# Fused attention and two feed-forward layers: five score banks in the first batch, the first projection's weights brought in two chunks a pair and rounded on ScalarE

**Profiler page.** The page is one execution under the profiler, slowest core; times in us unless marked ns, Lnnn a source line. Parts: engine busy times, 40 slices in busy tenths (PEclk is TensorE's granted clock), DMA queues, the critical chain, the costliest instruction groups (busy, mean ns, idle before and its releaser), DMA issues.

```text
span 1094.0 us, 14468 instructions
## 1 busy us (share of the span) xinstructions
PE 1022.6 (93%) x5328; PEld 825.8 (75%) x5328; DVE 562.2 (51%) x1197; ACT 443.1 (41%) x915; POOL 254.6 (23%) x189
## 2 busy tenths in 40 slices
PE   3776888899999999989999998999999999999998
PEld 2554665677777778888888886888888888888897
DVE  6776544566666650016478767533443343443443
ACT  4574444466656644435456655321211211121111
POOL 6365564544434402400012211021000000000000
PEclk9888888899999999999999999999999999999999
DMA  5323344433444114634255533010100000010010
GB/s 179 105 85 105 114 140 152 132 114 114 154 139 141 66 49 139 199 107 126 59 164 154 165 103 108 25 54 20 39 1 1 18 22 1 1 39 1 1 39 20
DMA packets 49125, 92.70 MB, mean 85 GB/s; under 512 B 5536, under 2 KB 13728, under 8 KB 49056
## 3 DMA queue, kind: packets, MB, share of 16 engines
q1 hardware_dynamic: 49056, 91.78, 26.4%
HBM read 68.17 MB, written 23.59 MB: 84 GB/s over the span
## 4 chain that ended last, share of the span: by engine, by line
PE 76%; POOL 6%; DMA 6%; DVE 5%; ACT 3%; issue 2%; SPq 1%; ACTq 0%; POOLq 0%
PE psum L1040 18%; PE psum L1021 18%; PE psum L168 15%; PE psum L1018 14%; DMA h_in<-spill 3%; DMA w_in_stage<-in_w_in 3%; PE psum L711 2%; PE psum L701 2%; PE psum L760 2%; PE psum L753 2%; PE psum L694 1%; POOL q_hl L401 1%; POOL wa_lo L409 1%; DVE low L612 1%; POOL k_lo L390 1%
## 5 line engine op out<-in xcount | busy, mean ns | idle before, releaser
L929 ACT ACTIVATE g_hi<-h_in 128x512 fp32r<-128x512 f32 (+1 forms) x160 | 93.7, 586 | 341.4 <-PE psum L1021 266.8
L934 DVE TENSOR_TENSOR g_lo<-h_in,g_hi 128x512 fp32r<-128x512 f32 (+1 forms) x160 | 103.8, 649 | 153.3 <-ACT g_hi L929 153.0
L457 ACT ACTIVATE psum<-psum,low 128x128 f32<-128x128 f32 (+1 forms) x144 | 76.0, 528 | 136.1 <-DVE low L612 135.3
L168 PE MATMUL psum<-x_hi,wa_hi 128*128 128x512 f32 (+1 forms) x320 | 124.8, 390 | 4.5 <-ACT stage L140 4.5
L168 PE MATMUL psum<-x_lo,wa_hi 128*128 128x512 f32 (+1 forms) x320 | 127.5, 398 | 0.0
L1018 PE MATMUL psum<-g_hi,wb_hi 128*128 128x512 f32 (+1 forms) x320 | 118.8, 371 | 6.0 <-DVE g_lo L934 5.6
L168 PE MATMUL psum<-x_hi,wa_lo 128*128 128x512 f32 (+1 forms) x320 | 121.9, 381 | 0.0
L1018 PE MATMUL psum<-g_lo,wb_hi 128*128 128x512 f32 (+1 forms) x320 | 117.8, 368 | 0.0
L1018 PE MATMUL psum<-g_hi,wb_lo 128*128 128x512 f32 (+1 forms) x320 | 117.8, 368 | 0.0
L1040 PE MATMUL psum<-x_hi,wa_lo 128*128 128x512 f32 (+1 forms) x320 | 117.7, 368 | 0.0
L1040 PE MATMUL psum<-x_lo,wa_hi 128*128 128x512 f32 (+1 forms) x320 | 117.7, 368 | 0.0
(11 more groups left out here) (99 smaller groups left out, 1887.6 us busy)
## 6 DMA issues: line engine op xcount, KB each, us to landing
spill<-stage SPq DMA_DIRECT2D x64, 256.0 KB, 3.3
h_in<-spill SPq DMA_DIRECT2D x64, 256.0 KB, 2.7
q_raw<-in_qT SPq DMA_DIRECT2D x15, 640.0 KB, 4.1
k_raw<-in_kT SPq DMA_DIRECT2D x15, 576.0 KB, 4.2
w_stage<-in_w_out SPq DMA_DIRECT2D x32, 256.0 KB, 2.9
q_nat<-in_q_nat SPq DMA_DIRECT2D x16, 320.0 KB, 4.0
v_nat<-in_v_nat SPq DMA_DIRECT2D x16, 320.0 KB, 4.5
w_in_stage<-in_w_in SPq DMA_DIRECT2D x16, 256.0 KB, 5.0
```

What stands on the lines that cost most here:

```text
L168: mm = pe.matmul(hid1(n), w[:, f, c * P:c * P + P], x[:, c, at:at + t], start=step == 0, stop=step == STEPS - 1)
L457: act.activation(exp_tile(p, i), score(i), ACT.Exp, bias=low[:, i:i + 1], accum_out=total[:, i:i + 1]).then_inc(s_exp, 1)
L929: act.activation(g_hi[:, n % G_RING, 0:t], h_in[:, n % H_RING, 0:t], ACT.Copy).then_inc(s_ghi, 1)
L934: dve.tensor_tensor(g_lo[:, n % G_RING, 0:t], h_in[:, n % H_RING, 0:t], g_hi[:, n % G_RING, 0:t].bitcast(F32), ALU.subtract).then_inc(s_gl ...
```

**Old kernel.**

- median of 3 runs: 1096.89 us
- profiled execution: 1095.84 us, span 1094.0 us
- busy: PE, DVE, ACT, POOL: 1022.6, 562.2, 443.1, 254.6 us
- PE busy in 0 to 45, 45 to 90, 90 to 135, 135 to 180, 180 to 240 us: 24.43, 32.09, 34.92, 39.94, 51.48 us
- PE busy in 240 to 300 us: 59.99 us
- granted TensorE clock in 0 to 240 us: 0.85 to 0.93 by stretch; 1.00 from 240 us on

**Computes.**

```python
scores = scale * q @ k.T            # causal mask, row maximum taken off, exp, divided by the sum
local  = softmax(scores) @ v
q_p    = phi(q)                     # phi(x) = x + 1 for x > 0, exp(x) otherwise
mem    = (q_p @ M_prev) / (q_p . z_prev + 1e-6)
x      = g * mem + (1 - g) * local  # g = sigmoid(beta), one for each head
h = x @ w_in;  y = (0 | (h+1)**2/4 | h by ranges of h) @ w_out
h2 = y @ w2_in;  out = (max(h2,0) + alpha * min(h2,0)) @ w2_out
```

**Change tried.**

- Batch 0 (pairs 0 to 3) uses five score banks, 0, 1, 2, 6 and 7; the later batches keep three.
- Iterations -1 to 6 each bring two weight chunks; iteration p brings chunks 2p+2 and 2p+3. The two chunks of iteration -1 are requested in the prologue.
- `wa_hi` is rounded by ScalarE (`round_w`) at two places of its order, before the exp of tile 8 and before the copy of the turned phi; GpSimd keeps the subtraction.
- VectorE's `make_phi` of the next pair moves from the end of the iteration before to after `normalise(p, 6)`, and `make_norm` to after `rest_of_x(p, 0)`.
- The load of `q_nat` stands ahead of that of z; ScalarE's `round_k` stands before the copy of the third transposed group, and `exp_neg` near the end.
- GpSimd's rests of k and q are two operations each, one for each head, and TensorE waits for each head's part.
- At the start the load and exp of beta and the gate come first.

```diff
-BANK = [2, 0, 1, 2, 0, 1, 0, 2, 0]
-FREED = [-1, 0, 0, 1, 2, 3, 5, 4, 7]
+BANK5 = [2, 0, 1, 6, 7, 2, 0, 1]
+BANK3 = [2, 0, 1, 2, 0, 1, 0, 2]
+FREED5 = [-3, -2, -1, 0, 0, 1, 2, 3, 5]
+FREED3 = [-1, 0, 0, 1, 2, 3, 5, 4, 7]
...
             def chunks(p):
-                return {2: (0, 2), 3: (2, 4), 4: (4, 8), 5: (8, 12), 6: (12, 16)}.get(p, (0, 0))
+                return (2 * p + 2, 2 * p + 4) if -1 <= p < FT // 2 - 1 else (0, 0)
...
 # SyncE
+                load_k(1)
                 load_vm(0)
-                load_k(1)
                 load_q(1)
+                for f in range(*chunks(-1)):
+                    load_w(f)
...
                 for p in range(PAIRS):
                     first, last = chunks(p)
                     if live(p + 1):
                         load_vm(p + 1)
                     if live(p + 2):
+                        load_q_nat(p + 2)
                         load_z(p + 2)
                     if p >= 5:
                         spill_h(sp, 4 * (p - 4) - 1)
                     for f in range(first, (first + last) // 2):
                         load_w(f)
...
                     if live(p + 3):
                         load_k(p + 3)
...
                     for f in range((first + last) // 2, last):
                         load_w(f)
...
                     if live(p + 3):
                         load_q(p + 3)
-                        load_q_nat(p + 3)
 # GpSimd
                 def split_w(f):
-                    pool.wait_ge(s_wstage[f % 2], 16 * (f // 2 + 1))
-                    pool.tensor_copy(wa_hi[:, f, :], w_in_stage[:, f % 2, :]).then_inc(s_whi, 1)
                     pool.wait_ge(s_whi, f + 1)
                     pool.tensor_tensor(wa_lo[:, f, :], w_in_stage[:, f % 2, :], wa_hi[:, f, :].bitcast(F32),
                                        ALU.subtract).then_inc(s_wlo, 1)
...
                     if live(p + 1):
                         times_z(p + 1)
+                    if first < last:
+                        split_w(first)
                     if live(p + 2):
                         scale_k(p + 2)
-                    for f in range(first, (first + last) // 2):
-                        split_w(f)
                     if live(p + 1):
                         times_norm(p + 1)
                     if live(p + 2):
+                        rest_of_k(p + 2)
                         negatives(p + 2)
-                        rest_of_k(p + 2)
-                    for f in range((first + last) // 2, last):
-                        split_w(f)
+                    if first < last:
+                        split_w(first + 1)
+                        pool.wait_ge(s_wlo, last)
                     if live(p + 2):
                         rest_of_q(p + 2)
 # ScalarE
+                def round_w(f):
+                    act.wait_ge(s_wstage[f % 2], 16 * (f // 2 + 1))
+                    act.activation(wa_hi[:, f, :], w_in_stage[:, f % 2, :], ACT.Copy).then_inc(s_whi, 1)
...
                         exps(p, 7)
                         prT_out(p, 1)
+                    if first < last:
+                        round_w(first)
+                    if here:
                         exps(p, 8)
+                    if two_ahead:
+                        round_k(p + 2)
+                    if here:
                         prT_out(p, 2)
                         filled(p, 0)
                     if ahead:
                         exps(p + 1, 0)
-                    if two_ahead:
-                        round_k(p + 2)
...
                     if here:
                         filled(p, 2)
+                    if first < last:
+                        round_w(first + 1)
                     if ahead:
                         phi_out(p + 1)
-                    if two_ahead:
-                        exp_neg(p + 2)
+                    tails_out(p)
                     if ahead:
                         exps(p + 1, 4)
-                    tails_out(p)
-                    if ahead:
                         exps(p + 1, 5)
                     if here:
                         round_x(p, 1)
+                    if two_ahead:
+                        exp_neg(p + 2)
                     if ahead:
                         exps(p + 1, 6)
 # VectorE
                     if here:
                         lows(p, 7)
                         normalise(p, 6)
                         if ahead:
-                            make_norm(p + 1)
+                            make_phi(p + 1)
                         lows(p, 8)
                         normalise(p, 7)
...
                         normalise(p, 8)
                         rest_of_x(p, 0)
                     if ahead:
+                        if here:
+                            make_norm(p + 1)
                         lows(p + 1, 1)
...
                     if here:
                         rest_of_x(p, 1)
-                    if two_ahead:
-                        make_phi(p + 2)
                     if ahead:
                         lows(p + 1, 6)
                         normalise(p + 1, 5)
 # TensorE
-                for i in range(5):
+                for i in range(6):
                     scores(0, i)
                 turn_phi(0)
                 turn_tails(-1)
-                scores(0, 5)
                 scores(0, 6)
```

More of the change, by code:

```diff
@@ L29 @@
 PROB_AT = [sum(QPAD if a is None else P * (t + 1) for a, t in TILES[:i]) for i in range(NT + 1)]
-BANK = [2, 0, 1, 2, 0, 1, 0, 2, 0]
-TAIL_AT = 224
+BANK5 = [2, 0, 1, 6, 7, 2, 0, 1]
+BANK3 = [2, 0, 1, 2, 0, 1, 0, 2]
+TAIL5_AT = 6 * 512 + 224
+TAIL3_AT = 224
 HALF_S = S // 2
-FREED = [-1, 0, 0, 1, 2, 3, 5, 4, 7]
+FREED5 = [-3, -2, -1, 0, 0, 1, 2, 3, 5]
+FREED3 = [-1, 0, 0, 1, 2, 3, 5, 4, 7]
 GROUPS = [(0, 1, 2), (3, 4, 5), (6,), (7,), (8,)]
@@ L76 @@
 LAG = 3
-PAIRS_IN_PLACE = PAIRS
 def after(eng, sem, value):
@@ L244, in fused_kernel, with tail_at, bank, score @@
             s_turn_sb = sem("s_turn_sb")
-            def score(i):
-                if i == NT - 1:
[L248 to L256, removed]
+            def tail_at(p):
+                return TAIL5_AT if p < HP else TAIL3_AT
+            def bank(p, i):
+                return (BANK5 if p < HP else BANK3)[i]
+            def score(p, i):
+                if i == NT - 1:
+                    return flat[:, tail_at(p):tail_at(p) + S]
+                return psum[:, bank(p, i), 0:KEYS[i]]
             def prob_tile(i):
@@ L274, in chunks @@
             def chunks(p):
-                return {2: (0, 2), 3: (2, 4), 4: (4, 8), 5: (8, 12), 6: (12, 16)}.get(p, (0, 0))
+                return (2 * p + 2, 2 * p + 4) if -1 <= p < FT // 2 - 1 else (0, 0)
             def attend_sync(sp):
                 def load_k(p):
-                    after(sp, s_klo, p + 1)
+                    after(sp, s_klo, 2 * p)
                     sp.dma_start(k_raw[:], kT_in[p]).then_inc(s_k, 16)
                 def load_q(p):
-                    after(sp, s_qlo, p + 1)
+                    after(sp, s_qlo, 2 * p)
                     sp.dma_start(q_raw[:], qT_in[p]).then_inc(s_q, 16)
@@ L302, in load_w @@
                     sp.dma_start(w_in_stage[:, f % 2, :], w1_in[:, f, :]).then_inc(s_wstage[f % 2], 16)
+                sp.dma_start(beta_in[:, 0:H], beta.partition_broadcast(P)).then_inc(s_beta, 16)
                 for a in range(2):
@@ L308, in attend_sync @@
                 load_z(0)
-                sp.dma_start(beta_in[:, 0:H], beta.partition_broadcast(P)).then_inc(s_beta, 16)
+                load_k(1)
                 load_vm(0)
-                load_k(1)
                 load_q(1)
+                for f in range(*chunks(-1)):
+                    load_w(f)
                 load_q_nat(1)
@@ L316, in attend_sync @@
                 load_q(2)
-                load_q_nat(2)
                 for p in range(PAIRS):
@@ L373, in times_z @@
                     if p > 0:
-                        pool.wait_ge(s_qlo, p + 2)
+                        pool.wait_ge(s_qlo, 2 * p + 2)
                     pool.tensor_tensor(phi_z[:], phi[:], z_row[:].unsqueeze(1).to_broadcast([P, KT, 2, D]),
@@ L389, in rest_of_k @@
                     after(pool, s_score, NT * (p - 1))
-                    pool.tensor_tensor(k_lo[p % 2][:], k_raw[:], k_hi[p % 2][:].bitcast(F32), ALU.subtract)\
-                        .then_inc(s_klo, 1)
+                    for a in range(2):
+                        pool.tensor_tensor(k_lo[p % 2][:, a], k_raw[:, a], k_hi[p % 2][:, a].bitcast(F32),
+                                           ALU.subtract).then_inc(s_klo, 1)
                 def rest_of_first_k(a):
@@ L399, in rest_of_q @@
                     pool.wait_ge(s_qhi, p + 2)
-                    pool.wait_ge(s_klo, p + 2)
-                    pool.tensor_tensor(q_hl[p % 2][D:P], q_raw[D:P], q_hl[p % 2][D:P].bitcast(F32), ALU.subtract)\
-                        .then_inc(s_qlo, 1)
+                    pool.wait_ge(s_neg, p + 1)
+                    for a in range(2):
+                        if a:
```

(49 more changed lines are left out.)

**Effect.** The edit cost 4.8% of the run time.

The changed kernel takes 1146.85 us (median of 4 runs, 1145.32 to 1153.89) against 1096.53 us: ratio 1.0478, 95% interval 1.0448 to 1.0508, about 50 us slower. The profiled execution took 1145.32 us, span 1143.5 us.

The account below looks back on a forecast made before the run. A round of waits between engines paces the loop up to pair 7, then TensorE alone. Seven iterations grow from 185 to 213 us, 28 more, and the start adds about 2: 1127 us, range 1100 to 1143.

Parts of the forecast that it names:

- Direction and mechanism: Up to pair 7: loads behind times_z and the rest of k delay ScalarE's exps; 28 us more, slower given 0.81.
- The base without waits: Seven iterations before pair 7, if weights came for nothing: 4 x 18 to 20 and 3 x 25, about 150 us.
- The two waits: ScalarE, each iteration: about 6 us before the exp of tile 8, 4 us before the copy of phi.
- the 0.9 for two issues: Part of ScalarE's first wait: two load issues after times_z, about 0.9 us together, an estimate.
- the sum: Seven iterations before pair 7: 213 us against 185, 28 us more, with about 2 more at the start.
- an overlap that did not come: Iterations 4 to 6, with projection steps: about 25 us without weights, put at about 31 with both delays.
- the start: Before the first exp: the first chunk is rounded ahead of it, adding about 2 us.
- three terms: Iterations 0 to 3: 20.3 + 6 + 4, about 30 us each, for a plain iteration and two delays.
- Five banks: Said not to shorten the round; if chunks land early, they and the even spread save about 35 us: 1062 us.

**Why the prediction was right in kind and too small.**

1127 us was forecast, 1100 to 1143, and 1146.9 measured: 30 us of loss were foreseen, and 50 came. The main cause of the loss: the changed kernel asks for each weight chunk in the iteration that uses it, behind `times_z` for the first and behind the rest of k for the second, and ScalarE must round it in the middle of the softmax's work. ScalarE stood still 67.4 us before 13 chunks between 46 and 270 us. With the same loads asked for one iteration earlier, and nothing but the order of the SyncE queue changed, the kernel took 1070.4 us instead of 1146.9: 76 us less, and 26 less than before the change.

- **Direction and mechanism were right.** The prediction said that the first load had come to stand behind `make_phi` and `times_z`, the second behind `make_norm`, `times_norm` and the rest of k, and that the exps hang behind both. The chain of waits shows this round, link by link: `times_z` 1.54, transfer 3.58, rest of k 2.79, transfer 5.06 us.
- **It takes both the late request and the wait on ScalarE.** With GpSimd rounding the chunks again they were as late (69.6 us of waiting, on GpSimd), and the kernel took 1092.4 us. With `make_phi` and `make_norm` back in their old places the chunks were asked for sooner, ScalarE's waiting fell to 24.2 us, and the kernel took 1100.5 us. The wait on GpSimd was not free, though: 1092.4 us is 22 more than with the early loads.
- **The base without waits was right in sum.** "About 150 us" was forecast for seven iterations if weights came for nothing; with the early loads they took 154.6, from the first x_hi of pair 0 to that of pair 7 (x_hi is ScalarE's rounded copy of what attention gives; TensorE's values, the products with v in two groups a pair, come just before it). In part this is luck: iterations 0 to 3 took 83.8 where 72 to 80 were forecast, and 4 to 6 took 70.8 where 75 were.
- **The two waits were nearly right.** 6 us were forecast for the first wait of an iteration and 4 for the second. From iteration 1 on the first took 6.0 to 7.3 us, and the second 3.1 to 5.4 in all iterations; only the first wait of iteration 0 was far off (9.65). Of its parts the 0.9 for two issues was too much: 0.4 us lay between the end of `times_z` and the start of the transfer in iteration 1, since the transfer's 3.58 us count from its issue.
- **What failed is the sum: an overlap that did not come, and terms that were each too small.** The forecast had 213 us for seven iterations and 2 for the start. The first wait of iteration 0 lies ahead of the first x_hi, and the last interval has no first wait, so between the first x_hi of pairs 0 and 7 this means 207 us (four times 30, twice 31, and 25 for the last), with 8 at the start. Measured were 224.7 and 12.3, which is 17.7 (10.0 in iterations 0 to 3, 7.7 in 4 to 6) and 4.3 more; after pair 7 the kernel was 2.3 us quicker. That is the 20 us by which the forecast was short.
- **Iterations 4 to 6: the overlap that did not come.** The forecast took 25 us for an iteration with projection steps and put it at 31 with the two waits of 10, as if projection steps filled 4 of these 10. Iterations 4 and 5 took 33.2 and 33.8 us; 23.6, as with the early loads, and 10.3 of waiting on top make 33.9, so at most 0.6 us of the waiting was filled. TensorE's order is fixed, so its next projection steps stand behind the values that wait for ScalarE; in iterations 5 and 6 TensorE stood still 5.0 and 5.5 us before the first values, and 2.0 and 2.6 before the second. ScalarE's two waits in the interval of iteration 5 to 6 (idle time in brackets):

```profile
222.49 0.63 ACT L501 ACTIVATE wa_hi<-w_in_stage 128x512 fp32r<-128x512 f32 x1 [3.08 <-DMA w_in_stage<-in_w_in]
...
238.04 0.63 ACT L501 ACTIVATE wa_hi<-w_in_stage 128x512 fp32r<-128x512 f32 x1 [7.28 <-DMA w_in_stage<-in_w_in]
```

- **Iterations 0 to 3: three terms, each a little small.** They took 130.0 us (33.5, 32.6, 32.0 and 31.9), not 120. The waits were 43.0 and not 40; without waits, as with the early loads, the four took 83.8 and not 80; 3.2 are left, which the clock, below, may account for.
- **The start was sized too small by its wait.** About 2 us were forecast, and 6 of waiting in iteration 0; the first x_hi came 12.3 us later (46.9 against 34.5), and ScalarE's wait ahead of it, for chunk 2 (the first of iteration 0), was 9.65:

```profile
41.04 0.63 ACT L501 ACTIVATE wa_hi<-w_in_stage 128x512 fp32r<-128x512 f32 x1 [9.65 <-DMA w_in_stage<-in_w_in]
```

With the early loads this wait is 0.4 and the first x_hi comes at 37.5 us, 2.9 later than before, although the first exp still waits for chunk 0 (19.0 us there, 19.1 in the changed kernel, 11.7 before). With chunks 0 and 1 rounded later the first exp came at 14.0, the wait for chunk 2 grew to 10.7, and the kernel took 1143.7 us.
- **A term that was left out: TensorE's clock.** The granted clock, a mean over a stretch between its levels of 1.2 GHz (0.50) and 2.4 GHz (1.00), was 0.73 to 0.77 from 45 to 180 us after the change (columns of the table by stretch: length, busy us of PE, PEld, DVE, ACT and POOL, clock, DMA share, GB/s):

```profile
45.00:90.00 45.00, 24.89 (x144) 18.45 (x140) 21.82 (x65) 18.76 (x45) 17.72 (x14) 0.73 0.22 72
90.00:135.00 45.00, 24.11 (x148) 17.57 (x148) 21.65 (x60) 19.86 (x50) 18.66 (x14) 0.74 0.26 88
```

With early loads it was higher in the same stretches:

```profile
45.00:90.00 45.00, 33.81 (x220) 25.47 (x220) 31.30 (x90) 29.32 (x76) 28.18 (x22) 0.81 0.39 131
90.00:135.00 45.00, 40.27 (x254) 30.11 (x253) 31.54 (x90) 30.28 (x74) 27.95 (x22) 0.92 0.42 140
```

The second values of iterations 0 to 3, before which TensorE waited 4.5 to 5.9 us for ScalarE, ran at a granted clock of 0.50 to 0.54 and took 3.02 to 3.04 us. Those of iterations 4 to 6, after waits of 2.0 to 2.6 us, ran at 1.00 and took 1.64. From the chain of waits, iterations 3 and 4:

```profile
157.01 3.04 PE psum L769 x20
...
190.63 1.64 PE psum L769 x20
```

With the early loads they took 1.64 to 1.66 us from iteration 1 on, so 1.4 us more lay on the round in iterations 1 to 3. (The first values ran at 0.50 there too, 2.83 us as in the changed kernel, so they make no difference.) An iteration less its two waits and less the same iteration with the early loads leaves -0.2, 0.7, 1.5 and 1.2 us in iterations 0 to 3, and -0.6, -0.2 and 0.4 in 4 to 6. That is where the second values differ (in iteration 0 they hardly do, 3.04 and 2.91). By these pieces the clock's share would be some 3 us of the kernel; it is an estimate, and no run separates it.
- **Five banks gave nothing that shows.** With the early loads the kernel took 1070.4 us with five and 1070.0 with three.

The page "TensorE: Matmul & The Clock Gate" of the Trainium skill, section "HAM oscillation — how this bites in real kernels", describes a matmul kernel in which a wait for a transfer parts the stretches of matmuls, TensorE falls back to the lower clock in each wait, and the next stretch starts there. The trace agrees for the second values, with 3.02 us at 0.54 after 5.9 us of waiting in iteration 1. The Trainium skill's page "Trainium Kernel Development and Optimization", section "Best Practices", says "Double-buffer for performance: Overlap DMA with compute". Here the stage had two slots in both kernels; the 76 us show that the request has to come early too.

**What to carry to other kernels.**

Two slots overlap a transfer with work only if the request stands in the queue ahead of what the iteration itself still has to finish: read, for each load, what the queue waits for just before it, and how long before the consumer that ends. Before work moves to a less busy engine, look whether it brings a wait with it. Here 67 us of waiting on ScalarE, which carries the softmax, went with a kernel 76 us slower than with early loads, and 70 us of it on GpSimd with one 22 us slower. And work that stands behind a wait in an engine's fixed order does not fill that wait: count the wait on top of it.

**What the runs showed of the hardware that was not expected.**

The same 20 matmuls of the second values took 3.02 to 3.04 us at a granted clock of 0.50 to 0.54 after TensorE had waited 4.5 to 5.9 us, 1.64 us at 1.00 after waits of 2.0 to 2.6 us, and 1.59 us at 1.00 when 22 unused matmuls ran until just before. The wait just ahead does not tell the clock by itself: with the early loads the first values of iterations 1 to 3 ran at 0.50 (2.83 us) after waits of 3.4, 3.4 and 0.7 us. Busy engines were not needed for the loss: after the change TensorE was busy 25 of the 45 us from 45 to 90, ScalarE 19, VectorE 22 and GpSimd 18, and no engine was near full while an iteration took 32 us.
